# Gated linear attention with a complex decay: the second half's scaling loop carries the first half's chunks, with scaled queries and keys passed through DRAM

## The chip, the cores and the metric

One core of a Trainium2 chip runs the whole program. The metric is the device time of one execution in microseconds (us); the smaller, the better. The program has five engines, each with its own instruction queue run in order: PE (TensorE, matrix products; its weight loads are listed apart as PEld), DVE (VectorE), ACT (ScalarE), POOL (GpSimd) and SP (SyncE, here only for issuing transfers). Engines wait for each other by semaphores.

## The reference

Three layers run one after the other: attention, a mixture of experts, a dense layer. Only the attention is touched. It computes, for each of 4 x 8 heads and 768 steps, a complex 48 x 48 state that decays by a complex factor per row and takes in one outer product per step:

```python
mag = np.sqrt(a_re * a_re + a_im * a_im)
scale = np.minimum(mag, 0.999) / (mag + 1e-06)
a_re_n, a_im_n = (a_re * scale, a_im * scale)
for t in range(S):
    ar, ai = (a_re_n[:, :, t, :, None], a_im_n[:, :, t, :, None])
    new_re = ar * S_re - ai * S_im
    new_im = ar * S_im + ai * S_re
    kv = np.einsum('bhd,bhe->bhde', k[:, :, t], v[:, :, t])
    S_re, S_im = (new_re + kv, new_im)
    y[:, :, t] = np.einsum('bhd,bhde->bhe', q[:, :, t], S_re)
```

The result, transposed to 3072 rows of 384, goes on to the experts.

## The kernel before

The 32 heads are worked in two halves (`GROUPS` = 2) of 16 heads. Within a half the 768 steps are 8 chunks of 96 steps (`CHUNK`), so 16 heads x 8 chunks fill 128 partitions. Each half has two stages, and the second half starts when the first has done both.

**The piece stage.** Each of the 128 rows forms the running product of its 96 complex factors, in 8 pieces of 12 steps (`PIECE`). DVE does a piece in `cumulate(s)`: 12 steps of three operations (L400 product, L405 subtraction, L407 or in the last step L411 addition), each step waiting for the one before. In the gaps between them other work stands, by a table of slots: slot 2l comes after the product of step l, slot 2l+1 after its addition. `mag2` (L314) and `normalise` (L321 to L334) prepare the next piece's factors, `norm` (L342) and `scale_kq` (L356 to L369) multiply the queries and keys of the piece before by the running product and by its inverse. ACT works beside it in a fixed order for each piece: `cum_squares` (L244), `norm_recip` (L250, L252), `roots` of the next piece (L228 to L239), then `copy_transposes` (L261), then `squares` (L221). PE transposes the scaled queries and keys of a piece by 24 instructions (L498) into four PSUM banks, and ACT copies them to `QT` and `KT` in SBUF (L261).

**The chunk stage.** For each chunk PE forms the scores of 16 heads, four to a bank (L517), turns the keys back to time order (L525, copied by ACT at L287), forms the new products of keys and values (L535), the outputs (two terms for a head, L549 and L551) and, but for the last chunk, the state with its real and imaginary rows swapped (L558, in two rounded parts). DVE masks the scores (L441), adds the products to the state (L453), splits it (L457) and decays and turns it (L461, L465, L470). ACT copies the outputs (L299) and stores them (L302). POOL loads the values of a chunk (L177), SP all the rest (L191, L197).

The order of work on each engine is written out by hand; nothing is planned at run time. In the fp32 matrix products with an own weight of 96 columns every product is two instructions, in the transposes it is one.

## Time and profile before

| | |
|---|---|
| time, median of 3 runs | 1203.54 us (1202.87 to 1205.74) |
| the profiled execution | 1203.06 us, its span 1201.5 us |
| PE busy in the span | 903.8 us (75%) |
| DVE busy | 580.8 us (48%) |
| ACT busy | 405.0 us (34%) |
| granted TensorE clock, mean of the span | 0.882 |
| attention | from 0 to about 515 us |

The span runs from the first instruction to the last; a little time lies around it, and the profiled execution's own time stands beside it. Busy shares are means over stages with different limits, so the attention has to be read stage by stage. The granted clock is a share of full speed; TensorE has two levels, 1.2 and 2.4 GHz, which show as 0.5 and 1.0.

### The profile page before, as it was taken

How to read it: one execution, taken by the hardware profiler on the slowest of the kernel's cores; microseconds unless marked ns; L12 is line 12 of the kernel's file. 1: busy time of each engine (PE TensorE's matmuls, PEld its weight loads, DVE VectorE, ACT ScalarE, POOL GpSimd, SP SyncE). 2: the span in 40 equal slices, each digit the busy share in tenths (PEclk: the TensorE clock that was granted, in tenths of full speed). 3: DMA queues.
4: the chain of work that ended last, by engine and by line, in shares of the span. 5: the costliest groups of instructions: out<-in, count | busy, mean ns of one | idle time of the engine just before them, and what ended most of it. 6: DMA issues, size and time to landing. Idle time of an engine off the chain costs nothing. (4 is left out here: it accounts for less than half of the span.)

```text
span 1201.5 us, 16961 instructions
## 1 busy us (share of the span) xinstructions
PE 903.8 (75%) x5689; PEld 764.2 (64%) x5690; DVE 580.8 (48%) x1317; ACT 405.0 (34%) x721; POOL 75.0 (6%) x111
## 2 busy tenths in 40 slices
PE   0222499951223699965789999759999999999998
PEld 0222399951223599932667777548888888888887
DVE  6999935539999645505122121233333343333333
ACT  4566532334765423221012111213222323233222
POOL 1000000000000000000110010150101010000000
PEclk9766599985566799977799999969999999999999
DMA  4121211211221012164575544150110102000000
GB/s 112 66 79 60 79 41 48 53 43 40 79 79 40 1 41 53 39 209 169 198 275 172 206 145 131 39 156 2 35 44 27 53 13 67 1 27 1 27 1 27
DMA packets 45165, 89.47 MB, mean 74 GB/s; under 512 B 4288, under 2 KB 28096, under 8 KB 44704
## 3 DMA queue, kind: packets, MB, share of 16 engines
q1 hardware_dynamic: 35232, 67.66, 16.3%
q0 software_dynamic: 4224, 12.98, 4.2%
q10 hardware_dynamic: 5632, 7.87, 2.1%
q8 instruction: 41, 0.67, 0.2%
q14 instruction: 36, 0.29, 0.1%
HBM read 72.76 MB, written 15.73 MB: 74 GB/s over the span
## 5 line engine op out<-in xcount | busy, mean ns | idle before, releaser
L498 PE MATMUL bank<-attention 128*96 128x128 f32 x384 | 84.7, 415 | 225.2 <-ACT attention L261 136.8
L498 PEld LDWEIGHTS bank<-attention 128*96 128x96 f32 x384 | 73.4, 197 | 235.8 <-ACT attention L261 146.4
L1371 PE MATMUL bank<-dense_xT,w_in_split 128*128 128x512 f32 x864 | 214.5, 393 | 1.4 <-DVE dense_xT L1281 1.4
L1382 PE MATMUL bank<-dense_hT,w_out_split 128*128 128x512 f32 x864 | 211.6, 389 | 0.0
L1300 DVE TENSOR_TENSOR leaky<-low,bank 128x512 f32<-128x512 f32 x96 | 66.0, 688 | 248.1 <-ACT low L1335 248.1
L1371 PEld LDWEIGHTS bank<-dense_xT,w_in_split 128*128 128x128 f32 x864 | 162.1, 189 | 35.2 <-DVE dense_xT L1281 1.8
L1382 PEld LDWEIGHTS bank<-dense_hT,w_out_split 128*128 128x128 f32 x864 | 162.0, 188 | 34.5 <-DVE dense_hT L1303 0.8
L1335 ACT ACTIVATE low<-bank 128x512 f32<-128x512 f32 x96 | 57.4, 598 | 276.1 <-PE bank L1371 276.1
L549 PE MATMUL bank<-attention 96*96 96x96 f32 x512 | 85.9, 249 | 0.2
L551 PE MATMUL bank<-attention 96*96 96x96 f32 x512 | 85.2, 248 | 0.0
L1181 DVE TENSOR_SCALAR expert_hT<-bank 128x128 f32<-128x128 f32 x64 | 18.6, 291 | 118.5 <-PE bank L1123 118.2
L400 DVE TENSOR_TENSOR attention<-attention 128x192 f32<-128x192 f32 x190 | 67.7, 356 | 5.8
L1123 PEld LDWEIGHTS bank<-expert_xT,w_even 128*128 128x128 f32 x384 | 53.0, 202 | 22.6 <-issue 9.9
L1303 DVE TENSOR_TENSOR dense_hT<-leaky,dense_hT 128x512 fp32r<-128x512 f32 x96 | 65.7, 685 | 0.1
L1123 PEld LDWEIGHTS bank<-expert_xT,w_odd 128*128 128x128 f32 x384 | 50.1, 191 | 22.4 <-issue 10.8
L549 PEld LDWEIGHTS bank<-attention 96*96 96x96 f32 x512 | 64.0, 165 | 0.5 <-issue 0.5
L551 PEld LDWEIGHTS bank<-attention 96*96 96x96 f32 x512 | 64.0, 165 | 0.0
L1123 PE MATMUL bank<-expert_xT,w_even 128*128 128x128 f32 x384 | 54.0, 287 | 8.3 <-issue 7.2
L1150 ACT ACTIVATE expert_hT<-bank 128x128 f32<-128x128 f32 x64 | 17.8, 278 | 122.8 <-PE bank L1123 122.5
L1344 ACT CAST dense_hT<-leaky 128x512 fp32r<-128x512 f32 x96 | 58.8, 612 | 0.2 <-DVE leaky L1300 0.2
L1123 PE MATMUL bank<-expert_xT,w_odd 128*128 128x128 f32 x384 | 51.0, 276 | 8.3 <-issue 8.3
L517 PE MATMUL bank<-attention 96*96 96x96 f32 x512 | 54.9, 250 | 2.9 <-ACT attention L279 1.7
(173 smaller groups left out, 1228.8 us busy)
## 6 DMA issues: line engine op xcount, KB each, us to landing
w_even<-in_moe_w SPq DMA_DIRECT2D x8, 1536.0 KB, 10.1
w_odd<-in_moe_w SPq DMA_DIRECT2D x8, 1536.0 KB, 9.3
attention<-in_a_re SPq DMA_DIRECT2D x16, 288.0 KB, 2.9
attention<-in_a_im SPq DMA_DIRECT2D x16, 288.0 KB, 3.2
attention<-in_v POOLq DMA_DIRECT2D x16, 288.0 KB, 4.8
attention<-in_k SPq DMA_DIRECT2D x16, 288.0 KB, 3.6
attention<-in_q SPq DMA_DIRECT2D x16, 288.0 KB, 3.9
x_rows<-attention ACTq DMA_DIRECT2D x16, 288.0 KB, 2.6
```

The lines of the kernel that those rows point to most:

```text
L400: nc.vector.tensor_tensor(product, last.unsqueeze(1).broadcast_to([P, 2, 2, D]), a[:, :, l].unsqueeze(2).broadcast_to([P, 2, 2, D]), ALU.m ...
L498: ins = nc.tensor.transpose(psT[n % 4][:D2, i * P:(i + 1) * P], tile[:, (j % NB) * TPB + i].rearrange("p c d -> p (c d)"), ident)
L517: ins = nc.tensor.matmul(psA[j % 2][:, i], KT[:, j * QUAD + i, t], QT[:, j * QUAD + i, t], start=True, stop=True)
L549: nc.tensor.matmul(psY_wide[j][:, i:i + 2], AT[:, h // QUAD, h % QUAD], V_wide[:, t % 2, h:h + 2], start=True, stop=False)
L551: ins = nc.tensor.matmul(psY_wide[j][:, i:i + 2], QT[:, h, t], state_wide[:, h:h + 2], start=False, stop=True)
L1123: ins = nc.tensor.matmul(psH[f % 4], W1[half][:, k, f * P:(f + 1) * P], xT[:, k], start=(k == 0), stop=(k == KD - 1))
L1300: nc.vector.tensor_tensor(act_h[:, g % 3], low[:, g % 3], psH[g % 3], ALU.max).then_inc(s_act, 1)
L1303: nc.vector.tensor_tensor(hT[:, (g - 1) % HR, 1], act_h[:, (g - 1) % 3], hT[:, (g - 1) % HR, 0].bitcast(F32), ALU.subtract).then_inc(s_hl, 1)
L1335: nc.scalar.mul(low[:, g % 3], psH[g % 3], 0.01).then_inc(s_low, 1)
L1344: nc.scalar.copy(hT[:, (g - 1) % HR, 0], act_h[:, (g - 1) % 3]).then_inc(s_hh, 1)
L1371: ins = nc.tensor.matmul(psH[g % 3], W_in[:, a, k, f * P:(f + 1) * P], xT[:, n % 2, b, k], start=(k == 0 and (a, b) == SPLIT[0]), stop=(k ...
L1382: ins = nc.tensor.matmul(psO[m], W_out[:, a, f, m * P:(m + 1) * P], hT[:, g % HR, b], start=(f == 0 and (a, b) == SPLIT[0]), stop=(f == KF ...
```

## The change

Both halves' pieces now run as one series of 16 (`PIECES`), and all 16 chunks (`CHUNKS`) as another beside it. The loop over the halves is written out.

- SP stores each piece's scaled keys and queries to two tensors in DRAM (`k_dram`, `q_dram`), 128 rows of 4,608 bytes each (`store_kq`). POOL loads a chunk from there with time on the partitions (`load_chunk`): for each of 96 steps and 16 heads a run of 384 bytes.
- PE transposes a chunk's keys and queries in 8 turns of four (`transposes`), through two PSUM banks, and ACT copies each turn (`copy_transposes`). The keys by time order need no turning back any more: `KB` is what was loaded. The transposes of a piece (L498) and those of the keys (L525) with their copies are gone.
- The state is swapped in one fp32 product a half (`swaps`) and no longer in two rounded parts; ACT's rounding (L294) and DVE's split (L457) are gone. A half's first chunk has no state to read: its outputs have one term.
- In the pieces of the second half, chunk n's masks and growth stand in slots of piece n + 9, its decay, turn and new state in slots of piece n + 10. Chunk 7 and the chunks of the second half come after the last piece.
- The order on ACT in a piece becomes: `cum_squares`, `norm_recip`, `copy_y` of the chunk before, `roots`, `copy_transposes` of the next chunk, `squares`.
- The rows of a piece lie by chunk and then head instead of head and then chunk, so the loads of decay, keys and queries read 8 x 16 rows. The values come in with heads beside each other, in runs of 1,536 bytes. The slots of `norm` and of some of the scaling move by one.

```diff
-    MAG2_SLOT, NORM_SLOT, SCALE_SLOTS, NORMALISE_SLOTS = 0, 4, (6, 8, 10, 12, 14), (15, 17, 19, 21)
+    MAG2_SLOT, NORM_SLOT, SCALE_SLOTS, NORMALISE_SLOTS = 0, 5, (7, 9, 10, 12, 14), (15, 17, 18, 21)
+    TURN_SLOTS, EVEN_SLOT, STATE_SLOT, MASK_SLOTS, GROW_SLOTS = (1, 2), 3, 4, (6, 8, 11, 13), (16, 19)
...
-    qv, kv, arv, aiv = (t.rearrange("b h (c l) d -> (b h c) (l d)", l=CHUNK) for t in (q, k, a_re, a_im))
-    vv = v.rearrange("b h (c t) e -> (b h) c t e", t=CHUNK)
+    qv, kv, arv, aiv = (t.rearrange("b h (c l) d -> c (b h) (l d)", l=CHUNK) for t in (q, k, a_re, a_im))
+    vv = v.rearrange("b (c t) n -> c t b n", t=CHUNK)
...
+            def load_chunk(n):
+                g, t = divmod(n, NC)
+                if t == 0:
+                    for done in s_store:
+                        pool.wait_ge(done, (g + 1) * NP // 2 * 32)
+                if n >= 2:
+                    pool.wait_ge(s_tr, turn_of(n - 2, TURNS - 1) + 1)
+                    if (n - 2) % NC < NS:
+                        pool.wait_ge(s_G, 2 * (step_of(n - 2) + 1))
+                for tile, src, done in ((KB, k_dram, s_kb), (QB, q_dram, s_qb)):
+                    rows = src[g * P + t * NH:g * P + (t + 1) * NH].rearrange("h (l d) -> l h d", d=D2)
+                    pool.dma_start(tile[:, n % 2], rows).then_inc(done[n % 2], 16)
...
+            def store_kq(p):
+                g, s = divmod(p, NP)
+                sp.wait_ge(s_kq, p + 1)
+                for tile, dst in ((ks, k_dram), (qs, q_dram)):
+                    rows = dst[g * P:(g + 1) * P, s * PIECE * D2:(s + 1) * PIECE * D2]
+                    sp.dma_start(rows, tile[:, p % 2].rearrange("p l c d -> p (l c d)")).then_inc(s_store[p % 2], 16)
...
+            for p in range(2, PIECES):
+                if p + 1 < PIECES:
+                    load_a(p + 1)
+
+                store_kq(p - 2)
+                load_kq(p)
...
+            def cum_squares(p):
+                act.wait_ge(s_cum, p + 1)
+                if p + 2 < PIECES:
+                    act.wait_ge(s_m2, p + 3)
...
+            def copy_transposes(n):
+                for j in range(TURNS):
+                    use = turn_of(n, j)
+                    act.wait_ge(s_tr, use + 1)
+                    if j == 0 and n >= 2:
+                        act.wait_ge(s_y, 2 * (n - 1))
+                    out = (KT if j % 2 == 0 else QT)[:, n % 2, j // 2]
+                    nc.scalar.copy(out.rearrange("p h t -> p (h t)"), psT[use % 2][:D2, 0:QUAD * CHUNK]).then_inc(s_ev, 1)
...
+            for p in range(PIECES + 1):
+                if p >= 1:
+                    cum_squares(p - 1)
+                    norm_recip(p - 1)
+                if p >= NP + 2:
+                    copy_y(p - NP - 2)
+                if p + 1 < PIECES:
+                    roots(p + 1)
+                if p == NP + 1:
+                    copy_transposes(0)
+                    copy_ends(0)
+                if NP < p < PIECES:
+                    copy_transposes(p - NP)
+                if p + 2 < PIECES:
+                    squares(p + 2)
+            copy_y(NC - 1)
+            copy_transposes(NC)
+            copy_ends(1)
+            for n in range(NC, CHUNKS):
+                if n + 1 < CHUNKS:
+                    copy_transposes(n + 1)
+                copy_y(n)
...
+            def beside(p, slot):
+
+                grows, moves = p - NP - 1, p - NP - 2
+                if moves >= 0:
+                    if slot == EVEN_SLOT:
+                        decay(moves)
+                    if slot in TURN_SLOTS:
+                        turn(moves, TURN_SLOTS.index(slot))
+                    if slot == STATE_SLOT:
+                        step_state(moves)
...
+                if grows >= 0 and slot in MASK_SLOTS:
+                    mask(grows, MASK_SLOTS.index(slot))
+                if grows >= 0 and slot in GROW_SLOTS:
+                    grow(grows, GROW_SLOTS.index(slot))
...
+            norm(PIECES - 1)
+            for j in range(2):
+                turn(NS - 1, j)
+            decay(NS - 1)
+            scale_kq(PIECES - 1, 0)
+            step_state(NS - 1)
+            for n in range(1, SCALE):
+                scale_kq(PIECES - 1, n)
+            for j in range(NQ):
+                mask(NS, j)
+            for j in range(NQ):
+                mask(NC, j)
...
+            def transposes(n):
+                pe.wait_ge(s_kb[n % 2], 16 * (n // 2 + 1))
+                pe.wait_ge(s_qb[n % 2], 16 * (n // 2 + 1))
+                for j in range(TURNS):
+                    use = turn_of(n, j)
+                    if use >= 2:
+                        pe.wait_ge(s_ev, use - 1)
+                    tile = (KB if j % 2 == 0 else QB)[:, n % 2]
+                    for i in range(QUAD):
+                        ins = nc.tensor.transpose(psT[use % 2][:D2, i * CHUNK:(i + 1) * CHUNK],
+                                                  tile[:, j // 2 * QUAD + i], ident[:CHUNK, :CHUNK])
+                    ins.then_inc(s_tr, 1)
...
+            def swaps(n):
+                m = step_of(n)
+                for j in range(2):
+                    pe.wait_ge(s_gr, 2 * m + j + 1)
+                    nc.tensor.matmul(psG[j].rearrange("p h e -> p (h e)"), swap,
+                                     grown[:, j * HB:(j + 1) * HB].rearrange("p h e -> p (h e)"),
+                                     start=True, stop=True).then_inc(s_sw, 1)
+
+            for n in range(CHUNKS):
+                if n % NC == 0:
+                    transposes(n)
+                    transpose_ends(n // NC)
+                scores(n, 0)
+                if n % NC < NS:
+                    products(n)
+                    transposes(n + 1)
+                scores(n, 1)
+                outputs(n)
+                if n % NC < NS:
+                    swaps(n)
```

In `scores(n, half)` PE forms two of a chunk's four banks of scores, `products(n)` the products of its keys and values, `outputs(n)` its outputs. `mask`, `grow`, `turn`, `decay` and `step_state` are DVE's operations of L441, L453, L465, L461 and L470 before, with `turn` now waiting for its own half of the swapped state.

## Rows read from the trace of the kernel before

**Rows 1.** Busy time of each engine in two stretches, pieces and chunks; granted clock third from last.

```profile
50.00:75.00 25.00, 9.41 (x43) 8.49 (x44) 24.29 (x72) 18.49 (x30) 0.00 (x0) 0.57 0.14 48
425.00:450.00 25.00, 25.00 (x286) 24.73 (x285) 13.47 (x24) 7.76 (x16) 1.96 (x2) 1.00 0.19 49
```

**Rows 2.** Timeline of DVE in one piece: start us, us, engine, line, operation.

```profile
61.05 0.20 DVE L411 TENSOR_TENSOR attention<-attention 128x48 f32<-128x48 f32 x1
...
62.67 0.36 DVE L400 TENSOR_TENSOR attention<-attention 128x192 f32<-128x192 f32 x1
...
63.43 0.36 DVE L400 TENSOR_TENSOR attention<-attention 128x192 f32<-128x192 f32 x1
...
64.73 0.36 DVE L400 TENSOR_TENSOR attention<-attention 128x192 f32<-128x192 f32 x1
...
66.63 0.36 DVE L400 TENSOR_TENSOR attention<-attention 128x192 f32<-128x192 f32 x1
...
77.99 0.20 DVE L411 TENSOR_TENSOR attention<-attention 128x48 f32<-128x48 f32 x1
```

**Rows 3.** Timeline of DVE in one chunk: decay, mask, turn.

```profile
169.57 0.95 DVE L461 TENSOR_TENSOR attention<-attention 96x768 f32<-96x768 f32 x1 [4.50 <-PE bank L558]
...
170.45 0.55 DVE L441 TENSOR_TENSOR attention<-bank,attention 96x384 f32<-96x384 f32 x1
...
170.92 1.01 DVE L465 TENSOR_TENSOR attention<-bank,attention 96x384 f32<-96x384 f32 x2
```

**Rows 4.** Timeline of ACT in the piece of rows 2.

```profile
64.49 0.68 ACT L250 ACTIVATE attention<-attention 128x576 f32<-128x576 f32 x1 [2.04 <-DVE attention L342]
...
65.80 0.67 ACT L228 ACTIVATE attention<-attention 128x576 f32<-128x576 f32 x1
...
70.33 3.18 ACT L261 COPY attention<-bank 96x512 f32<-96x512 f32 x6
```

**Rows 5.** Timeline of PE's weight loads in one chunk, which run just ahead of its matmuls.

```profile
169.20 0.85 PEld L517 LDWEIGHTS bank<-attention 96*96 96x96 f32 x8
169.97 0.38 PEld L525 LDWEIGHTS bank<-attention 96*96 96x96 f32 x4
170.30 0.76 PEld L517 LDWEIGHTS bank<-attention 96*96 96x96 f32 x8
...
173.45 2.80 PEld L535 LDWEIGHTS bank<-attention 96*96 96x96 f32 x32
...
181.61 0.17 PEld L558 LDWEIGHTS bank<-state_high,swap_rounded 96*96 96x96 f32 x1
...
182.22 0.85 PEld L517 LDWEIGHTS bank<-attention 96*96 96x96 f32 x8
```

**Rows 6.** Timeline of ACT in that chunk: the copy of four turned keys.

```profile
170.58 0.47 ACT L287 COPY attention<-bank 96x384 f32<-96x384 f32 x1 [1.24 <-PE bank L525]
```

**Rows 7.** Timeline of PE's weight loads in a piece, and where the first chunk stage begins.

```profile
70.94 4.93 PEld L498 LDWEIGHTS bank<-attention 128*96 128x96 f32 x24 [12.01 <-ACT attention L261]
...
150.19 4.93 PEld L498 LDWEIGHTS bank<-attention 128*96 128x96 f32 x24 [1.86 <-ACT attention L261]
155.11 0.24 PEld L505 LDWEIGHTS bank<-attention 128*96 128x96 f32 x2
```

**Rows 8.** DMA issues: names, engine, count, size of one, median us from issue to landing.

```profile
attention<-in_a_im SPq DMA_DIRECT2D x16, 288.0 KB, 3.2
attention<-in_v POOLq DMA_DIRECT2D x16, 288.0 KB, 4.8
...
x_rows<-attention ACTq DMA_DIRECT2D x16, 288.0 KB, 2.6
...
dense_x<-x_rows SPq DMA_DIRECT2D x6, 768.0 KB, 4.7
```

**Rows 9.** Timeline of PE's weight loads: second half's first scores, and first load after its outputs.

```profile
412.81 0.76 PEld L517 LDWEIGHTS bank<-attention 96*96 96x96 f32 x8 [1.09 <-ACT attention L261]
...
513.59 0.09 PEld L565 LDWEIGHTS bank<-attention 128*1 128x1 f32 x2
```

More of the change, by code:

```diff
@@ new lines, in er_ei, with decay, turn @@
+            def er_ei(n):
+                return (ET[:, c, n % NC].unsqueeze(2).broadcast_to([D2, NH, D]) for c in range(2))
+            def decay(n):
+                er, ei = er_ei(n)
+                dve.wait_ge(s_sw, 2 * step_of(n) + 2)
+                nc.vector.tensor_tensor(grown, grown, er, ALU.mult).then_inc(s_dve, 1)
+                made["even"] = steps(1)
+            def turn(n, j):
+                er, ei = er_ei(n)
+                h = slice(j * HB, (j + 1) * HB)
+                if n % NC == 0 and j == 0:
+                    dve.wait_ge(s_ev, ends_of(n // NC) + 1)
+                dve.wait_ge(s_sw, 2 * step_of(n) + j + 1)
+                nc.vector.tensor_tensor(turned[:, h], psG[j], ei[:, h], ALU.mult).then_inc(s_tu, 1)
@@ new lines, in step_state @@
+            def step_state(n):
+                m = step_of(n)
+                dve.wait_ge(s_dve, made["even"])
+                dve.wait_ge(s_tu, 2 * m + 2)
+                dve.wait_ge(s_y, 2 * n + 2)
+                nc.vector.tensor_tensor(state, grown, turned, ALU.add).then_inc(s_st, 1)
+            def beside(p, slot):
[7 more added lines that the diff above has]
+                        step_state(moves)
+                if slot == MAG2_SLOT and p + 1 < PIECES:
+                    mag2(p + 1)
+                if slot == NORM_SLOT and p >= 1:
+                    norm(p - 1)
+                if slot in SCALE_SLOTS and p >= 1:
+                    scale_kq(p - 1, SCALE_SLOTS.index(slot))
+                if slot in NORMALISE_SLOTS and p + 1 < PIECES:
+                    normalise(p + 1, NORMALISE_SLOTS.index(slot))
+                if grows >= 0 and slot in MASK_SLOTS:
+                    mask(grows, MASK_SLOTS.index(slot))
+                if grows >= 0 and slot in GROW_SLOTS:
+                    grow(grows, GROW_SLOTS.index(slot))
@@ new lines, in _ @@
+            mag2(0)
+            for n in range(NORMALISE):
+                normalise(0, n)
+            for p in range(PIECES):
+                cumulate(p)
+            norm(PIECES - 1)
[10 more added lines that the diff above has]
+                mask(NC, j)
@@ L474, in _ @@
+            for n in range(NC, CHUNKS - 1):
+                for j in range(2):
+                    grow(n, j)
+                for j in range(2):
+                    turn(n, j)
+                mask(n + 1, 0)
+                decay(n)
+                mask(n + 1, 1)
+                step_state(n)
+                for j in range(2, NQ):
+                    mask(n + 1, j)
+            done = steps(0)
+            dve.wait_ge(s_dve, done)
             nc.vector.tensor_reduce(under, least, AX_X, ALU.min).then_inc(s_dve, 1)
-            dve.wait_ge(s_dve, GROUPS * DVE_STEPS + 1)
+            dve.wait_ge(s_dve, done + 1)
@@ L563, in _, with scores @@
-            pe.wait_ge(s_mask, GROUPS * NC * NQ + START)
+            def scores(n, half):
+                pe.wait_ge(s_ev, turn_of(n, TURNS - 1) + 1)
+                for j in range(half * NQ // 2, (half + 1) * NQ // 2):
+                    b = n * NQ + j
+                    if b >= 2:
+                        pe.wait_ge(s_mask, b - 1)
+                    for i in range(QUAD):
+                        ins = nc.tensor.matmul(psA[j % 2][:, i], KT[:, n % 2, j, i], QT[:, n % 2, j, i],
+                                               start=True, stop=True)
+                    ins.then_inc(s_qk, 1)
@@ new lines, in swaps @@
+            def swaps(n):
+                m = step_of(n)
+                for j in range(2):
+                    pe.wait_ge(s_gr, 2 * m + j + 1)
[14 more added lines that the diff above has]
+                    swaps(n)
```

617 lines of the change are left out of this document (265 added, 352 removed).

## The prediction, made before the changed kernel was run

> **What bounds the kernel now.** I read the busy times by stage first. In the piece stage DVE is busy 24.3 of 25 us while PE runs little and at a granted clock of 0.57; in the chunk stage PE is busy 25 of 25 at 1.00 and DVE about half [rows 1]. So each half costs a DVE stage and then a PE stage, and neither engine is wanted in the other's stage. The timelines then give both paces: a piece takes 16.94 (77.99 - 61.05) on DVE [rows 2], a chunk 13.02 (182.22 - 169.20) on PE [rows 5]. The second half's chunks run from 412.81 to 513.59, 100.8 [rows 9]; less seven of 13.02 that leaves 9.6 for the last chunk. Nothing behind 513.59 changes, so the question is when the new kernel gets there.
>
> **What is removed, and what a slot costs.** The first half's chunk stage, some 100 us, goes into gaps of the second half's pieces. A gap is not free: a step alone takes 0.76 (62.67 to 63.43), with a 0.75 operation in it 1.30, with a 1.35 one 1.90 [rows 2]. So an operation adds its length less 0.21. Masks, growth and turns read PSUM and run 0.47 to 0.55, decay and new state 0.95 [rows 3]: eight at 0.34 and two at 0.74 add 4.2 to a piece that carries both parts.
>
> **A carrying piece, walked** (times from the end of the piece before). ACT's order decides. With turns, decay and state in slots 1 to 4, `norm` begins at 5.2; ACT follows behind its 0.75, at 6.0. `norm_recip` takes 1.31 and `roots` 4.53 [rows 4]; between them now stands `copy_y`, two copies of 0.47 [rows 6] with a wait and an issue, 1.4 by estimate. Copies of the next chunk's transposes thus begin at 13.2. PE has done two turns and stands, since there are two banks; six more turns must come before the chunk's second pair of scores, which stands behind them in PE's queue. At the upper level a turn of four takes 0.33 (169.97 to 170.30), and its copy begins 0.61 after its start [rows 5, 6]; with the copy's 0.47 and a tenth back (my estimate) a bank comes round in 1.19, and the scores' first bank is there 4.7 after the copies began. At the lower level a 128-column transpose takes 0.205 (24 in 4.93), against 0.12 later [rows 7], so four of 96 columns 0.62; the same walk gives 6.2. PE has stood for some 8 us by then, and in the pieces a burst of 5 us after 12 idle stays slow to its end, while at 150.19 the slow part lasts to 155.1 [rows 7]. I take the slow one, 6.0. So the mask of slot 11 is ready at 19.2. DVE gets there at 10.9 (5.8 for three steps, then 2.24, 1.64 and the sixth step's 1.2). It waits 8.3, and all that stands behind it on DVE, the running product itself, waits too. A carrying piece takes 16.94 + 4.2 + 8.3 = 29.4. Outputs (5.4) and swaps then end at about 27, before slot 1 of the next piece asks for them.
>
> **The series.** The eighth piece ends at 61.05 + 5 x 16.94 = 145.8 [rows 2] (it now carries the ninth's factors). The ninth takes 16.7 (no product in its first step, two copies of the ends): 162.5. Its scaled keys and queries of piece eight are ready at 156.6, in slot 14. Two stores and two loads of 576 KB follow. No row has that size: 288 KB stored land in 2.6, 768 KB loaded in 4.7, so 2.1 for 480 KB [rows 8]; 1,152 KB would take 6.4 stored, and 8.6 loaded from the 4.8 of the values [rows 8], whose runs are as many and half as long. Bounds: 2.6 and 4.8 if size costs nothing, and the rival below. With 15.0 the chunk lands at 171.6; ACT is through `roots` at 172.1. Eight turns at the lower level and their last copy take 6.6, the first scores 1.0: 179.2. DVE has stood at slot 6 since 166.4, 12.8. Then 2.84 of products [rows 5] and eight turns (4.33) put the second scores at 187.9 against an arrival at 184.0, 3.9. The tenth piece: 16.94 + 2.0 + 12.8 + 3.9 = 35.6, to 198.1. Five pieces of 29.4 lead to 345.1. The last has no `mag2`, `normalise` and `roots`: 13.6 + 4.2 and a wait of 3.0, to 365.9.
>
> **The way to the second half's chunks.** DVE needs 10.2 until the last piece is scaled (ACT's squares 1.4, `norm` and minimum 1.0, two turns, decay and state 2.8, scaling 5.0), then 6.4 + 8.6 for store and load, then 6.6 of turns: first scores at 397.7 instead of 412.8 [rows 9]. Masks and outputs of chunk 7 are hidden under the transfers; without that cover they would cost 8.
>
> **The second half's chunks.** Scores 0.77 a bank (169.20 to 169.97), products and outputs 8.16 (173.45 to 181.61) [rows 5]. Gone are the four turns back with their waits and the rounded swap, 0.61 (181.61 to 182.22). New are eight turns, 4.33, and an fp32 swap: four passes over 384 columns at the 0.085 that a 96-column pass takes in those 8.16, 1.36. Sum: 3.1 + 8.16 + 4.33 + 1.36 = 16.9, with PE never waiting but for the copies. Loads of a chunk are issued a whole period ahead, 16.9 against 8.6 and POOL's own work. The first chunk has half its outputs, 14.2. So 14.2 + 6 x 16.9 + 9.6 = 125.2, and the end is at 522.9, 9.3 later than 513.59.
>
> **The start.** The first loads keep bytes and runs but read 8 x 16 rows and come in another order; what DVE waits for first is a load of 3.2 [rows 8]. Nothing shows its new price, so 0 to +3.2; I take 1. Later loads have a piece's time. The Trainium skill, "DMA: Bandwidth & Descriptors", section "Why a DMA increments its semaphore by 16 and not by 1", says that the slowest dimension of either side sets how many of the 16 engines move a DMA, so 8 x 16 rows would use 8. By that rule the start would cost about 2 instead of 1 and the sum end 1 higher; no row here shows it.
>
> **Sum.** Profiled execution 1203.06 (span 1201.5) + 9.3 + 1 = 1213.4, and the median of the runs lies 0.5 above that execution: 1214, with its own range 1204 to 1223 (transfers' lower bounds take 7.6 off the last trip, my estimates of copies and handoffs some 4 either way).
>
> **Rivals.**
>
> *PE keeps the upper level among the pieces.* For it: its work there, 15 us a chunk, is several times that of a piece before. Against: the 8 us gap in each piece and the 0.57 of [rows 1]. It decides if the granted clock is 1.00 when ACT begins its copies. Each full piece then waits 7.0, not 8.3: 5 x 1.3, and 1.6 each at the tenth piece and before the second half's chunks, 0.5 in the last: 10 off, 1204, not slower; with short transfers too, 1196.
>
> *Short runs make the chunk loads slow.* The values' 192-byte runs land 1.6 later than a load of long runs of the same size (4.8 against 3.2 [rows 8]). I counted that once for a pair; if it grows with bytes, it is fourfold, 4.8 more each trip. Both trips stand open (tenth piece, second half's start): 9.6 more, 1224. Beyond about 16 us a load would bound every chunk. The Trainium skill, "DMA: Bandwidth & Descriptors", section "Specifications", asks for at least 512 bytes for full rate and says that below it the engine reads, modifies and writes; it speaks against runs of 384 bytes. The 1.6 of the values agrees in sign.
>
> *PE stays at the lower level through the carrying pieces.* Outputs would take 9.9 (64 passes at 0.154) and the swap 2.5, and end near 33, when the turn's slot comes at 31: about 2 for each of six pieces, 1226. Against: PE works without a long gap from 13 on, and 4.9 of work sufficed at 150 [rows 7].
>
> **How the numbers follow.** Chances: forecast 0.45, upper level 0.30, slow loads 0.15, lower level 0.10. A measurement here tells about 0.3%, 3.6 us, from no change, so faster is below 1199.9 and slower above 1207.1. The forecast's 0.45 lies 0.35 slower, 0.06 same, 0.04 faster; the upper level's 0.30 lies 0.16 faster (with short transfers), 0.14 same; the others are slower. That makes 0.20, 0.20 and 0.60. The range 1196 to 1227 leaves out what lies beyond either end case.
>
> **What would show it.** Ends of pieces on DVE about 29 apart from the tenth on, with a wait of 8 for PE before the third mask; ACT's copies of transposes beginning 13 after a piece's end, at a granted clock near 0.5; a first wait of about 13 before the first mask; some 29 to 32 from the last piece to the second half's first scores; chunks 16.9 apart there. I am wrong if those masks find their scores ready, if the trip through DRAM is far from 15, or if a chunk is near 13 again.

## The result and the profile after

The changed kernel takes 1225.2 us (median of 4 runs, 1224.16 to 1226.14) where the kernel before takes 1204.4 (4 runs beside it): a ratio of 1.0173, 95% interval 1.0155 to 1.0191, so 20.8 us slower. Forecast were 1214, 10 slower, and a range of 1196 to 1227. The direction held and the range too; the loss is twice the one forecast, so the question is which terms of the sum were too small.

The windows of the profile cut the changed kernel's execution where the prediction cuts it: eight pieces, the ninth, the tenth, five carrying pieces, the last, the way to the second half's first scores, its first chunk, the other seven, and all that lies behind. Columns are the stretch, its length, then busy time (and instructions) of PE, its weight loads, DVE, ACT and POOL, granted clock, DMA share, GB/s.

```profile
0.00:147.68 147.68, 0.00 (x0) 0.01 (x1) 130.20 (x374) 69.87 (x96) 3.50 (x18) 1.00 0.38 134
147.68:164.47 16.79, 0.00 (x0) 0.00 (x0) 16.34 (x50) 8.02 (x11) 0.58 (x1) 1.00 0.39 140
164.47:207.42 42.95, 29.34 (x182) 25.46 (x182) 18.81 (x54) 16.00 (x28) 5.93 (x7) 1.00 0.58 143
207.42:355.03 147.61, 104.67 (x820) 94.63 (x820) 105.19 (x286) 61.30 (x104) 13.08 (x15) 0.70 0.48 136
355.03:376.65 21.62, 18.91 (x146) 17.79 (x147) 17.53 (x53) 6.98 (x13) 0.00 (x0) 0.68 0.25 91
376.65:407.81 31.16, 17.75 (x133) 15.39 (x132) 11.01 (x19) 8.02 (x15) 5.22 (x6) 0.69 0.60 151
407.81:428.39 20.58, 20.58 (x133) 19.10 (x133) 3.20 (x7) 5.12 (x11) 2.16 (x3) 0.56 0.31 59
428.39:534.88 106.49, 102.42 (x1082) 93.62 (x1080) 40.32 (x70) 26.66 (x61) 13.53 (x16) 1.00 0.41 93
534.88:1222.50 687.62, 618.20 (x3038) 492.92 (x3037) 214.18 (x382) 169.60 (x330) 57.22 (x78) 0.95 0.26 88
```

The last row says that nothing changed behind the attention: before, 513.59 to 1201.5 is 687.9. All of the loss lies ahead of 534.88, which is 21.3 later than its counterpart [rows 9]. Against the forecast's own steps:

| stretch | forecast | measured | difference |
|---|---|---|---|
| to the end of the eighth piece | 146.8 | 147.68 | +0.9 |
| ninth piece | 16.7 | 16.79 | +0.1 |
| tenth piece | 35.6 | 42.95 | +7.3 |
| five carrying pieces | 147.0 | 147.61 | +0.6 |
| last piece | 20.8 | 21.62 | +0.8 |
| to the second half's first scores | 31.8 | 31.16 | -0.6 |
| its first chunk | 14.2 | 20.58 | +6.4 |
| six chunks | 101.4 | 96.86 | -4.5 |
| last chunk | 9.6 | 9.63 | 0 |

That adds up to 11.0, and 11.2 is what the run missed the forecast by. Two rows carry it. They are to be looked at next: DVE's waits in the tenth piece and in a carrying one (start, duration, the idle time before it and what ended it),

```profile
184.05 0.55 DVE L411 TENSOR_TENSOR attention<-bank,attention 96x384 f32<-96x384 f32 x1 [15.64 <-PE bank L574]
...
197.18 0.55 DVE L411 TENSOR_TENSOR attention<-bank,attention 96x384 f32<-96x384 f32 x1 [8.26 <-PE bank L574]
...
226.78 0.55 DVE L411 TENSOR_TENSOR attention<-bank,attention 96x384 f32<-96x384 f32 x1 [8.46 <-PE bank L574]
```

and PE's weight loads at the second half's start, with the same work of its second chunk behind them.

```profile
401.41 1.19 PEld L554 LDWEIGHTS bank<-attention 96*96 96x96 f32 x8 [5.22 <-issue]
402.85 1.19 PEld L554 LDWEIGHTS bank<-attention 96*96 96x96 f32 x8 [0.25 <-ACT attention L295]
...
407.81 2.63 PEld L574 LDWEIGHTS bank<-attention 96*96 96x96 f32 x16 [0.34 <-ACT attention L295]
410.32 5.24 PEld L586 LDWEIGHTS bank<-attention 96*96 96x96 f32 x32
415.37 1.31 PEld L554 LDWEIGHTS bank<-attention 96*96 96x96 f32 x8
...
429.98 2.80 PEld L586 LDWEIGHTS bank<-attention 96*96 96x96 f32 x32
432.66 0.71 PEld L554 LDWEIGHTS bank<-attention 96*96 96x96 f32 x8
433.81 0.72 PEld L554 LDWEIGHTS bank<-attention 96*96 96x96 f32 x8 [0.43 <-ACT attention L295]
```

In the carrying pieces DVE is busy 105.19 of 147.61, where a piece kept it at 24.29 of 25 [rows 1]. A carrying piece waits 8.46 where 8.3 was forecast, and ACT's copies of the next chunk's turns begin 13.1 after the end of the piece before (207.42), where 13.2 was forecast:

```profile
220.55 0.83 ACT L295 COPY attention<-bank 96x384 f32<-96x384 f32 x2
```

The tenth waits 15.64 and 8.26 where 12.8 and 3.9 were forecast. At 410.32 the 32 products take 5.24, in the next chunk 2.80 as in [rows 5]: PE goes through the first chunk at its lower level (granted clock 0.56 in the window above, mostly 1.2 of 2.4 GHz), and so it does in the tenth piece, where the weight loads of two turns, eight of them, take the same 1.20 and the 32 products the same 5.24:

```profile
175.95 1.20 PEld L554 LDWEIGHTS bank<-attention 96*96 96x96 f32 x8 [175.60 <-issue]
...
184.86 5.24 PEld L586 LDWEIGHTS bank<-attention 96*96 96x96 f32 x32
```

### The profile page after: what moved, and what is told of

Same layout as the page of the kernel before. It is cut to its first block and busy times, and to the rows that moved or that the text cites. A ratio compares the mean times of both kernels' runs of the same rounds, so it can differ in the third digit from the quotient of the medians.

```text
span 1222.5 us, 15247 instructions
## 1 busy us (share of the span) xinstructions
PE 911.9 (75%) x5529; PEld 758.9 (62%) x5530; DVE 556.8 (46%) x1287; ACT 371.6 (30%) x669; POOL 101.2 (8%) x142
## 3 DMA queue, kind: packets, MB, share of 16 engines
q0 software_dynamic: 9088, 31.86, 11.4%
## 5 line engine op out<-in xcount | busy, mean ns | idle before, releaser
L554 PE MATMUL bank<-attention 96*96 96x96 f32 x512 | 79.9, 326 | 217.1 <-DMA attention<-q_rows 176.0
L554 PEld LDWEIGHTS bank<-attention 96*96 96x96 f32 x512 | 63.1, 169 | 231.0 <-issue 180.8
L411 DVE TENSOR_TENSOR attention<-bank,attention 96x384 f32<-96x384 f32 x64 | 35.1, 550 | 136.6 <-PE bank L574 135.0
L601 PE MATMUL bank<-attention 96*96 96x96 f32 x512 | 85.3, 261 | 0.0
L295 ACT COPY attention<-bank 96x384 f32<-96x384 f32 x128 | 57.9, 475 | 77.3 <-PE bank L554 76.9
L604 PE MATMUL bank<-attention 96*96 96x96 f32 x448 | 76.7, 254 | 0.0
L574 PEld LDWEIGHTS bank<-attention 96*96 96x96 f32 x512 | 60.7, 204 | 14.3 <-issue 13.1
L574 PE MATMUL bank<-attention 96*96 96x96 f32 x512 | 63.0, 290 | 8.7 <-DVE attention L411 8.7
L601 PEld LDWEIGHTS bank<-attention 96*96 96x96 f32 x512 | 66.9, 179 | 0.1
L278 ACT ACTIVATE attention<-attention 128x1152 f32<-128x1152 f32 x16 | 18.6, 1163 | 143.1 <-issue 116.9
L586 PE MATMUL bank<-attention 96*96 96x48 f32 x448 | 51.7, 285 | 12.0 <-DVE attention L440 12.0
```

What stands on the lines that cost most here:

```text
L295: nc.scalar.copy(out.rearrange("p h t -> p (h t)"), psT[use % 2][:D2, 0:QUAD * CHUNK]).then_inc(s_ev, 1)
L554: ins = nc.tensor.transpose(psT[use % 2][:D2, i * CHUNK:(i + 1) * CHUNK], tile[:, j // 2 * QUAD + i], ident[:CHUNK, :CHUNK])
L574: ins = nc.tensor.matmul(psA[j % 2][:, i], KT[:, n % 2, j, i], QT[:, n % 2, j, i], start=True, stop=True)
L601: ins = nc.tensor.matmul(psY_wide[j][:, i:i + 2], AT[:, h // QUAD, h % QUAD], V_wide[:, n % 2, h:h + 2], start=True, stop=t == 0)
L604: ins = nc.tensor.matmul(psY_wide[j][:, i:i + 2], QT[:, n % 2, h // QUAD, h % QUAD], state_wide[:, h:h + 2], start=False, stop=True)
```

## Experiments

All are changes of the changed kernel (1225.2) unless another is named, each timed beside the kernel before (1203.7 to 1204.4). The ends of pieces and chunks come from their profiles. A trip, below, is the time from POOL's issue of a first chunk's keys to PE's first turn of it: 12.1 in the tenth piece of the changed kernel (163.89 to 175.95) and 9.9 at its second half's start (391.47 to 401.41).

**1. PE's order in the carrying pieces.**

```diff
-            def outputs(n):
+            def outputs(n, halves=(0, 1)):
...
-                for j in range(2):
+                for j in halves:
...
                 if n % NC < NS:
                     products(n)
+                if n < NS:
+                    scores(n, 1)
+                    outputs(n, (0,))
                     transposes(n + 1)
-                scores(n, 1)
-                outputs(n)
+                    outputs(n, (1,))
+                else:
+                    if n % NC < NS:
+                        transposes(n + 1)
+                    scores(n, 1)
+                    outputs(n)
                 if n % NC < NS:
                     swaps(n)
```

> Only PE's order in the carrying pieces changes: the second pair of scores and half the outputs of a chunk come before the next chunk's turns, the other half of the outputs after them. Theory A (the 8.4 us wait of each carrying piece is one of order: the second scores stand behind turns that must wait for ACT's copies): the wait before the third mask goes, 5 x 8.4 in the full pieces, some 8 of the 8.3 in the tenth and 3.8 in the last; pieces 21 to 22.5 us apart, attention's end near 485, run about 1175 (1170 to 1182). Rival B (PE is short of time in a carrying piece at its lower clock, whatever the order): the wait comes back before the turns or the next piece's first product, pieces 24 to 27 apart, run 1192 to 1210.

1177.78 us (1176.1 to 1179.57), ratio 0.9782 (0.9759 to 0.9804): 47 faster than the changed kernel and 26 faster than the one before. The waits for the third mask are gone, and DVE's last additions of two carrying pieces stand 21.09 apart:

```profile
224.59 0.20 DVE L497 TENSOR_TENSOR attention<-attention 128x48 f32<-128x48 f32 x1
...
245.68 0.20 DVE L497 TENSOR_TENSOR attention<-attention 128x48 f32<-128x48 f32 x1
```

Without a wait the forecast's own terms give 16.94 + 4.2 = 21.14. So both the price of a slot and the wait on top of it were right, and the wait is one of order, not a lack of PE time. The tenth piece's second wait falls to 2.74, its first stays (16.19).

**2. ACT's order instead of PE's.**

```diff
                     norm_recip(p - 1)
+                if NP + 1 < p < PIECES:
+                    copy_transposes(p - NP)
                 if p >= NP + 2:
                     copy_y(p - NP - 2)
...
-                if NP < p < PIECES:
-                    copy_transposes(p - NP)
+                if p == NP + 1:
+                    copy_transposes(1)
```

> The changed kernel with ACT's order alone altered: in the carrying pieces from the eleventh on, the copies of the next chunk's transposes come straight after the norm's reciprocal, ahead of the outputs' copies and the roots; PE's order stays. Theory A (the 8.4 us wait is set by ACT's order, as I had put it): copies begin at 7.3 to 8 instead of 13.1 after a piece's end, the wait for the third mask falls to 2 to 4, the roots come some 1 late to their slots, pieces 24 to 26 apart, run 1198 to 1210. Rival B (PE's order is all that counts, or PE gets to the turns late anyway): pieces 28 or more apart, run 1216 to 1226.

1202.25 us (1200.71 to 1203.94), ratio 0.9983 (0.9972 to 0.9994), 23 below the changed kernel. The copies begin at 216.25, 7.2 after the tenth piece's end at 209.07; the third mask waits 2.52, and a new wait for the roots appears:

```profile
222.48 0.55 DVE L413 TENSOR_TENSOR attention<-bank,attention 96x384 f32<-96x384 f32 x1 [2.52 <-PE bank L576]
...
227.67 0.76 DVE L356 TENSOR_TENSOR attention<-attention 128x576 f32<-128x576 f32 x1 [1.23 <-ACT attention L270]
```

"ACT's order decides" was thus true of 6 of the 8.4, and PE's order takes off all of it: the second scores need none of what they queue behind.

**3. PE kept at work while it waits for a half's first chunk.**

```diff
+            def fill(n):
+                use = turn_of(n, 0)
+                pe.wait_ge(s_kq, (n // NC + 1) * NP)
+                if use >= 2:
+                    pe.wait_ge(s_ev, use - 1)
+                for _ in range(FILL[n // NC]):
+                    nc.tensor.matmul(psT[use % 2][:, 0:P], ident, ident, start=True, stop=True)
...
                 if n % NC == 0:
+                    fill(n)
                     transposes(n)
```

with FILL = (64, 54) at first.

> Matmuls of the identity with itself, whose results nobody reads, keep PE at work while it waits for each half's first chunk through DRAM: 64 from the eighth piece's scaled keys on, 54 from the sixteenth's. Theory A (the 20.6 us of the second half's first chunk and the 8.3 us second wait of the tenth piece come from a granted clock that is still at the lower level when the transfers land): eight turns fall from 5.8 to about 4.1, products from 5.2 to 2.8, the first chunk from 20.6 to about 14.5, the waits of the tenth piece from 15.6 and 8.3 to about 13.5 and 4; run 1212 to 1216. Rival B (turns with waits for ACT's copies bring the clock down again at once, or the slow passes have another cause): first chunk still about 20, run 1222 to 1227.

1216.78 us (1215.95 to 1217.65), ratio 1.01 (1.0081 to 1.0119). Each part did what theory A says. In the tenth piece turns and products run at the upper level, and it waits 13.54 and 3.12:

```profile
176.10 0.67 PEld L555 LDWEIGHTS bank<-attention 96*96 96x96 f32 x8 [0.84 <-issue]
...
182.25 2.80 PEld L595 LDWEIGHTS bank<-attention 96*96 96x96 f32 x32
```

The second half's first chunk takes 13.2 (406.09 to 419.27). But the run gained only 8, just outside theory A's range, since the second fill was too long:

```profile
389.18 12.14 PEld L565 LDWEIGHTS bank<-attention 128*128 128x128 f32 x108
401.23 0.74 PEld L555 LDWEIGHTS bank<-attention 96*96 96x96 f32 x8
...
407.44 2.80 PEld L595 LDWEIGHTS bank<-attention 96*96 96x96 f32 x32
```

Its last piece ends at 369.36, 7.3 earlier than without fill; the chunk would be there 24.8 later (401.41 - 376.65), at 394.1, and PE comes to its turns at 401.23 only. With 20 matmuls in place of the 54:

> e2_fill with 20 matmuls instead of 54 ahead of the second half's first turns: in e2_fill these 54 took 12.1, from the outputs of chunk 7 on, some 6 longer than the load that they were to bridge. Theory A (PE's level before the turns is all that made the second half's first chunk 20.6): first scores 31 after the last piece's end as without fill, less 1.5 for faster turns, first chunk 13 to 14, run 1209 to 1212. Rival B (a short fill doesn't hold the level): first chunk 18 to 21, run 1215 to 1219.

1208.44 us (1207.99 to 1215.71), ratio 1.0044 (1.0025 to 1.0063). The turns follow the fill at the upper level, first scores come 30.0 after the last piece (399.12 - 369.13), and the first chunk takes 13.2:

```profile
389.54 4.55 PEld L565 LDWEIGHTS bank<-attention 128*128 128x128 f32 x40
394.34 0.67 PEld L555 LDWEIGHTS bank<-attention 96*96 96x96 f32 x8 [0.25 <-issue]
...
400.48 2.80 PEld L595 LDWEIGHTS bank<-attention 96*96 96x96 f32 x32
```

Filling these two places takes 16.8 off the run, of the 20.8 that the change lost; by the profiles 7.0 of it lies in the tenth piece, 1.2 on the way to the second half's first scores and 7.4 in its first chunk.

**4. The second chunk's loads held back.**

```diff
+                if t == 1:
+                    for done in (s_kb, s_qb):
+                        pool.wait_ge(done[(n - 1) % 2], 16 * ((n - 1) // 2 + 1))
```

> The loads of a half's second chunk are issued only once its first chunk has landed. Theory A (12.1 and 9.9 us from issue to transposes because four loads of 576 KB share the engines): both fall to about 8 (issue to landing of keys 6 to 7), the first mask of the tenth piece comes up to 4 earlier, the second half's first scores 2 earlier; run 1218 to 1221. Rival B (what takes the time is a load by itself, by its short runs): trips within 1 us of 12.1 and 9.9, run 1223 to 1227.

1223.19 us (1221.83 to 1224.84), ratio 1.0157 (1.0135 to 1.0179). From the issue of the keys to the turns 11.4 (163.59 to 175.04) and 10.0 (390.55 to 400.53), where four loads together take 12.1 and 9.9. Theory A falls: the other chunk's loads are not what makes the trip long.

**5. The same bytes in long runs.** The loads put the chunk's bytes in a wrong order, so this kernel tells times only.

```diff
-                    rows = src[g * P + t * NH:g * P + (t + 1) * NH].rearrange("h (l d) -> l h d", d=D2)
-                    pool.dma_start(tile[:, n % 2], rows).then_inc(done[n % 2], 16)
+                    rows = src[g * P + t * NH:g * P + (t + 1) * NH].rearrange("h (s w) -> (h s) w", w=NH * D2)
+                    pool.dma_start(tile[:, n % 2].rearrange("p h d -> p (h d)"), rows).then_inc(done[n % 2], 16)
```

> Chunk loads read the same bytes in rows of 6144 bytes instead of runs of 384: keys and queries of the right chunk, in a wrong order within it (the output isn't the reference's). Theory A (short runs halve the rate: 200 GB/s at full engines in these stretches, against 400 for the stores before them): four loads move at about 400, trips of 12.1 and 9.9 fall to 6 to 7, tenth piece 5 earlier, second half's chunks 3 earlier; run 1215 to 1219. Rival B (issue by POOL, 0.98 a load, or the number of loads sets it): trips 9 or more, run 1221 to 1226. If chunks in the second half were bound by their loads too, their 16.14 would fall; I expect 16.1.

1219.04 us (1218.85 to 1219.51), ratio 1.0122 (1.0104 to 1.0141). Trips of 9.3 (163.62 to 172.93) and 8.4 (388.40 to 396.82). The DMA view of the stretch from the last stores to the second half's turns (40 slices; busy share in tenths, then GB/s), first the changed kernel, 386.6 to 402,

```profile
DMA  0079999997000000099399989999999999999999
GB/s 0 0 311 407 407 395 395 431 407 311 0 0 0 0 0 0 0 207 143 121 340 318 173 188 256 140 187 205 187 197 176 210 237 187 237 224 232 255 177 197
```

then this one over the same 15.4.

```profile
DMA  9900000568699999998999999999999989998732
GB/s 395 383 0 0 0 0 0 96 112 207 255 335 287 319 255 255 255 330 231 243 271 303 291 263 223 251 315 287 223 271 255 255 219 331 339 359 295 279 128 88
```

At a busy share of 9 tenths, the stores (rows of 4608 bytes) move some 400 GB/s, the chunk loads in runs of 384 bytes about 200, in runs of 6144 about 270, both with the values' runs of 1,536 bytes among them. So long runs take 2.8 and 1.5 off the two trips, less than theory A said, and 6 off the run. Part of that may be POOL's: it issues such a load in 0.53 instead of 0.98 (163.62 to 164.15 and 163.89 to 164.87), and the experiment doesn't part the two. In the second half's later chunks nothing changes: their loads were hidden.

**6. Only the last eighth of a first chunk loaded late.**

```diff
-                if t == 0:
-                    for done in s_store:
-                        pool.wait_ge(done, (g + 1) * NP // 2 * 32)
...
+                if t == 0:
+                    for l0, l1, pieces in ((0, CHUNK - PIECE, NP - 1), (CHUNK - PIECE, CHUNK, NP)):
+                        for odd, done in enumerate(s_store):
+                            pool.wait_ge(done, 32 * ((g * NP + pieces + 1 - odd) // 2))
+                        for tile, src, done in ((KB, k_dram, s_kb), (QB, q_dram, s_qb)):
+                            rows = src[g * P + t * NH:g * P + (t + 1) * NH, l0 * D2:l1 * D2].rearrange("h (l d) -> l h d", d=D2)
+                            pool.dma_start(tile[l0:l1, n % 2], rows).then_inc(done[n % 2], 16)
+                    return
...
```

> Nothing but the loads of each half's first chunk changes: the seven eighths of it that lie in the first seven pieces are loaded a piece ahead, the last eighth (72 KB each of keys and queries) when the last piece is stored. Theory A (the trips of 12.1 and 9.9 are bytes moved at 200 GB/s, with other loads beside them): last eighth there 3 to 5 after its issue; the tenth piece then starts its copies when ACT is through its roots, some 2 earlier; the second half's turns follow the outputs of chunk 7 without a gap, 5 earlier, and at the upper level, so that its first chunk takes about 14 and not 20.6; run 1209 to 1214. Rival B (a trip is latency and issue, whatever its size): trips of 8 or more, run 1221 to 1226.

1208.58 us (1207.68 to 1209.74), ratio 1.0042 (1.0028 to 1.0057). The last eighths of keys and queries land 3.6 and 4.1 after their issue at the second half's start, and 5.5 and 6.3 in the tenth piece, where theory A said 3 to 5 and the second chunk's loads move beside them. The trip there falls from 12.1 to 7.0 (163.69 to 170.64): much of a trip goes with its bytes, but an eighth of the bytes still takes over half of it. In the tenth piece DVE now waits

```profile
181.00 0.55 DVE L416 TENSOR_TENSOR attention<-bank,attention 96x384 f32<-96x384 f32 x1 [12.77 <-PE bank L580]
...
194.13 0.55 DVE L416 TENSOR_TENSOR attention<-bank,attention 96x384 f32<-96x384 f32 x1 [8.26 <-PE bank L580]
```

12.77, the 12.8 of the forecast, which ACT's roots set (its first copy begins at 173.83, right behind them). So the transfer had cost 2.9 there, and the second wait is untouched by it. At the second half's start the turns come straight behind the outputs of chunk 7, at the upper level without any fill, and its first chunk takes 13.2 (399.02 to 412.21).

**7. The start.**

```diff
-    qv, kv, arv, aiv = (t.rearrange("b h (c l) d -> c (b h) (l d)", l=CHUNK) for t in (q, k, a_re, a_im))
+    qv, kv, arv, aiv = (t.rearrange("b h (c l) d -> (b h c) (l d)", l=CHUNK) for t in (q, k, a_re, a_im))
...
-                    rows = src[g * P + t * NH:g * P + (t + 1) * NH].rearrange("h (l d) -> l h d", d=D2)
+                    rows = src[g * P:(g + 1) * P].rearrange("(h c) (l d) -> c l h d", c=NC, d=D2)[t]
...
```

> The partitions of a, keys and queries are in the order of the kernel before again, so that each of these loads reads 128 rows of one dimension and not 8 x 16; the chunk loads take every eighth row of the stored ones, the same 384-byte runs. Theory A (8 x 16 rows move on half of the engines: 4 to 5 tenths of DMA share at 200 GB/s in the first 10 us, where before has 9 at 335 to 412): first squares back from 7.7 to about 5.3, first piece 2.4 earlier, and in the tenth piece the piece's own loads are out of the way sooner, up to 1; run 1221.5 to 1223. Rival B (the start is later because keys and queries are issued ahead of the second piece's factors, or by SP's 0.6 per issue): first squares at 7 or later, run 1224 to 1226.

1222.77 us (1221.11 to 1225.23), ratio 1.0156 (1.0139 to 1.0173). The first piece ends 3.1 earlier (26.72 against 29.79), and ACT's first squares, which wait for the imaginary factors, begin at 4.67 instead of 7.74, first the changed kernel,

```profile
7.74 1.16 ACT L251 ACTIVATE attention<-attention 128x1152 f32<-128x1152 f32 x1 [5.58 <-DMA attention<-in_a_im]
```

then this one.

```profile
4.67 1.16 ACT L251 ACTIVATE attention<-attention 128x1152 f32<-128x1152 f32 x1 [2.52 <-DMA attention<-in_a_im]
```

The DMA view of the first 30 us (slices of 0.75) says why. The changed kernel, where only loads of the factors, keys and queries move (from the 14th slice on), has a mean busy share of 5 tenths,

```profile
DMA  0005354799945445555555555541000000000000
GB/s 0 0 0 68 111 206 178 218 326 280 240 126 203 163 157 181 200 200 206 206 200 200 206 206 200 197 187 49 9 0 0 0 0 0 0 0 0 0 0 0
```

and this one of 9, and is through 7 us earlier.

```profile
DMA  0057999999999999972000000000000000000699
GB/s 0 0 65 233 393 350 270 344 344 399 280 261 264 230 261 277 360 280 95 12 0 0 0 0 0 0 0 0 0 0 0 0 0 0 0 0 0 68 330 363
```

At the second half's start a trip is 1.4 longer than with adjacent rows (388.20 to 399.51), which gives part of it back: the run gained 2.4.

**8. Together.** Experiments 1, 6 and 7, with ACT's copies of chunk 0 ahead of its reciprocal and roots in the tenth piece, and 36 matmuls of fill there.

```diff
+    FILL = (36, 0)
...
                     cum_squares(p - 1)
+                    if p == NP + 1:
+                        copy_transposes(0)
+                        copy_ends(0)
                     norm_recip(p - 1)
...
-                if p == NP + 1:
-                    copy_transposes(0)
-                    copy_ends(0)
```

> e1_order, e5_rows and e6_early together, with two more things in the tenth piece: ACT copies chunk 0's transposes ahead of its reciprocal and roots, and 36 matmuls that nobody reads precede these transposes on PE. If the terms are independent: 1177.8 less 2.4 (start), less some 11 in the tenth piece (first mask waits 4 and not 16, PE at the upper level), less 5 and 6.5 at the second half's start: about 1153 (1146 to 1158). If they overlap (ACT's reciprocal comes late to DVE behind the copies, or the second half's turns wait for something else): 1158 to 1168.

1147.18 us (1146.47 to 1148.82), ratio 0.953 (0.9514 to 0.9546). The parts add up, and a little more: the tenth piece takes 25.8 (161.36 to 187.13), the six after it 123.8 (169.2 in the changed kernel), the way to the second half's first scores 27.6.

**9. Products between the turns.** In the second half, on top of 8:

```diff
-                if n % NC < NS:
+                if n < NS:
                     products(n)
...
                     if n % NC < NS:
-                        transposes(n + 1)
+                        for w in range(4):
+                            transposes(n + 1, (2 * w, 2 * w + 1))
+                            products(n, (w,))
```

> e7_best, and in the second half's chunks a quarter of the products stands behind each pair of turns. Theory A (a pair of turns takes 1.10 though PE works 0.72 of it, since both banks wait for ACT's copies; 0.38 a pair is PE's wait): PE works through, a chunk falls from 16.14 to about 14.7, run 9 to 10 below e7_best. Rival B (the chunk is bound by ACT or by the chain products, growth, swap): chunk 15.7 or more, run within 3 of e7_best.

1149.56 us (1148.54 to 1152.11), ratio 0.9557 (0.9541 to 0.9573): no gain, yet chunks are 14.7 apart (376.23 to 390.97). Theory A holds for the chunk. What was won went in the first two chunks, 20.3 and 15.8: PE fell to the lower level in the middle of the second half's first turns,

```profile
336.55 0.71 PEld L561 LDWEIGHTS bank<-attention 96*96 96x96 f32 x8 [0.39 <-ACT attention L301]
337.65 1.20 PEld L561 LDWEIGHTS bank<-attention 96*96 96x96 f32 x8 [0.39 <-ACT attention L301]
```

though experiment 8 ran the same instructions up to there and kept the upper level. With fill ahead of chunk 7's second scores (24) and of these turns (12):

```diff
-    FILL = (36, 0)
+    FILL = (36, 12)
...
+                    if n == NS:
+                        fill(NC, 24)
                     scores(n, 1)
```

> e8_mix with PE kept at work round the second half's start: 24 matmuls that nobody reads before chunk 7's second scores, where e8_mix has PE idle for 6.6, and 12 between its outputs and the second half's first turns. Theory A (e8_mix gained 1.4 in every chunk but lost them again in the two first chunks, 20.3 and 15.9, because the granted clock fell to the lower level among the first turns): outputs of chunk 7 at the upper level, first chunk 12 to 13.5, all later ones 14.7, run 9 to 10 below e8_mix, 1139 to 1142. Rival B (the first chunk is slow for its loads or for the order of the products): first chunk 16 or more, run 1145 to 1151.

1146.84 us (1145.38 to 1153.17), ratio 0.9534 (0.9496 to 0.9573). The first chunk is down to 12.6 (338.45 to 351.05), but the next one takes 23.9 (351.05 to 374.91), and the run stays above theory A's range:

```profile
351.37 1.35 PEld L589 LDWEIGHTS bank<-attention 96*96 96x96 f32 x15 [0.16 <-issue]
355.41 1.20 PEld L561 LDWEIGHTS bank<-attention 96*96 96x96 f32 x8 [2.69 <-issue]
356.56 1.41 PEld L601 LDWEIGHTS bank<-attention 96*96 96x96 f32 x8
```

PE stood 2.69, since the third chunk's keys and queries had been issued only at 346.69, behind the first chunk's products; then every pass was slow for some 13 us. Since only the keys' buffer is read by the products, the queries can go ahead:

```diff
-                    if (n - 2) % NC < NS:
-                        pool.wait_ge(s_G, 2 * (step_of(n - 2) + 1))
...
-                for tile, src, done in ((KB, k_dram, s_kb), (QB, q_dram, s_qb)):
+                for tile, src, done in ((QB, q_dram, s_qb), (KB, k_dram, s_kb)):
+                    if done is s_kb and n >= 2 and (n - 2) % NC < NS:
+                        pool.wait_ge(s_G, 2 * (step_of(n - 2) + 1))
```

> e9_top, but a chunk's queries are loaded as soon as the turns of the chunk two before are through, and only its keys wait for that chunk's products. Theory A (in e9_top PE stood 2.7 us for the load of the second half's third chunk, the granted clock fell, and that chunk took 23.9 instead of 14.7): no such gap, first chunk about 12.6, all later ones 14.7, run 8 to 10 below e9_top's 1146.8, 1137 to 1140. Rival B (the clock falls without a gap too, somewhere among the second half's first chunks): one or two chunks of 16 to 24 remain, run 1142 to 1149.

1143.16 us (1137.14 to 1145.56), ratio 0.9473 (0.945 to 0.9497): 60.7 below the kernel before. The two windows of its second half, first chunk and the rest, are at a granted clock of 1.00 throughout,

```profile
343.76:356.13 12.37, 11.96 (x134) 11.31 (x133) 3.20 (x7) 4.73 (x11) 2.20 (x3) 1.00 0.55 118
356.13:454.00 97.87, 97.46 (x1083) 92.97 (x1082) 40.28 (x70) 26.62 (x61) 13.20 (x16) 1.00 0.42 102
```

and theory A holds for the chunks. The run gained 4 and not 8 to 10. In the profiled execution, at 1145.56 the longest of the five, one chunk's work in a carrying piece stayed at the lower level, and the last piece waited 5.63 for its swap; whether the others did so no trace shows, and what decides it isn't settled.

## Why the prediction was right in direction and too small

**Right.** The view that the first half's chunk stage is not hidden but paid in waits of the running product held step by step: the eighth and ninth piece, the 29.5 of a carrying piece (29.4), its wait (8.4 against 8.3), copies beginning 13.1 after a piece's end (13.2), the way of 31.2 to the second half's first scores (31.8), the last chunk. In the way luck had a part: the stores took 4.8 (386.69 to 391.47) and not 6.4, the loads 9.9 and not 8.6, and the two errors nearly cancel. Experiment 1 confirms the two parts of the 29.4 separately.

**The step that failed** is the one on PE's level: "at 150.19 the slow part lasts to 155.1", from which it took the level to be up again once eight turns were through [rows 7]. It used this to price the products and turns before the tenth piece's second mask at the upper level (3.9 of wait; measured 8.26) and the second half's first chunk (14.2; measured 20.58). Together these are 10.7 of the miss of 11. The row was also read too narrowly: shortly ahead of 150.19 PE had worked twice already,

```profile
139.74 3.22 PEld L498 LDWEIGHTS bank<-attention 128*96 128x96 f32 x16 [4.62 <-issue]
146.82 1.51 PEld L498 LDWEIGHTS bank<-attention 128*96 128x96 f32 x8 [3.85 <-ACT attention L261]
```

and had stood 1.86 since, where in the changed kernel it came to the tenth piece's turns from standing since the start (175.60) and to the second half's from 5.22. The runs showed in its place that PE, with 0.25 us of standing after each pair of turns for ACT's copies, went on at the lower level through the products and second scores too, for some 25 us in the tenth piece (175.95 to about 200.5) and from 401.41 to about 426. Fill before them removes both costs (16.8 of the run, more than the miss, for the slow turns themselves had been priced in). This is a matter of what PE did before, not of the data's arrival: in experiment 6 the chunk comes earlier, and the second wait stays 8.26. Which part of PE's work or standing kept the level down stays open; in the second half's second chunk turns with longer stands of 0.43 and 0.38 ran at the upper level throughout. The rival of a lower level through the carrying pieces had the right mechanism at the wrong place: in the pieces the outputs ran at the upper level (5.5 from 227.66) and hid.

**Terms that were off in size.** The load of the tenth piece: 12.1 from issue to turns instead of 8.6, with a store of 5.2 instead of 6.4; ACT would have been ready at 174.1, and the rest made the first wait 2.8 longer. Short runs were the rival's reason; they moved at half the stores' rate (200 against 400 GB/s), and without them that trip is 2.8 shorter (experiment 5, POOL's quicker issue included), while the loads of the second chunk, which experiment 4 held back, explain under 1. The start: 1 taken, 2.6 measured (first squares at 7.74, before at 5.12), of which faster pieces (16.84 against 16.94) had given 0.7 back by the eighth; experiment 7 takes 3.1 off. By the rule of the Trainium skill, "DMA: Bandwidth & Descriptors", section "Why a DMA increments its semaphore by 16 and not by 1", 8 x 16 rows move on half of the engines, and the estimate from it was 2; the trace agrees, with 5 tenths at about 200 GB/s where experiment 7 has 9 at up to 399. A chunk of the second half: 16.14 instead of 16.9, as eight turns take 4.0 (464.95 to 468.97) and not 4.33, scores 2.9, outputs and swap 6.5 instead of 6.7; six of these gave 4.5 back, without which the miss would have been 15.5.

## What to carry to other kernels

When work of one stage is put into gaps of another, write down each queue's order and ask of every instruction what it stands behind without needing it: here PE's order alone was worth 47 us, more than twice what the whole change had lost. Price every stretch that follows an idle PE at its slow rows until a row of that same work shows the shorter times; in experiment 9 a gap of 2.7 us in a stage that PE bounds came with 9 us of loss, and in experiment 3 filling such gaps with matmuls that nobody reads paid. Much of a round trip through DRAM on the path goes with its bytes: load all that is already stored ahead of time, so that only the last piece makes the trip.

## What the runs showed of the hardware

PE's level depends on more than the work at hand. In experiment 8 and the first run of 9 PE did the same up to the second half's turns: both stood 6.63 ahead of chunk 7's second scores, ran these at the lower level and the end of its outputs at the upper, and then stood 1.03 and 0.39 among the turns. Experiment 8 kept the upper level there, and the run of 9 lost it at the fourth pair of turns. In the second run of 9 it was low for some 13 us after 2.69 of standing. In the tenth piece the profile's clock column reads 1.00 over stretches (176 to 190) in which eight weight loads of turns take 1.20 and 32 products 5.24, what they take where the column reads 0.50 (401 to 420); there the durations are to be trusted. A DMA of 8 x 16 rows ran at about 200 GB/s with a mean busy share of 5 tenths, and loads in runs of 384 bytes at about 200 with 9 tenths, against some 400 for the stores' rows of 4608 bytes from 128 partitions.
